# The low-order parts of the down weights: subtracted on VectorE instead of GpSimd

**Trace summary.** The page is one execution under the profiler, slowest core; times in us unless marked ns, Lnnn a source line. Parts: engine busy times, 40 slices in busy tenths (PEclk is TensorE's granted clock), DMA queues, the critical chain, the costliest instruction groups (busy, mean ns, idle before and its releaser), DMA issues.

```text
span 590.0 us, 9391 instructions
## 1 busy us (share of the span) xinstructions
PE 536.1 (91%) x2960; PEld 467.1 (79%) x2960; DVE 362.8 (61%) x654; ACT 279.2 (47%) x609; POOL 234.9 (40%) x187
## 2 busy tenths in 40 slices
PE   4999893798998988989879999998999998999994
PEld 4989892698897978989867888886888886888883
DVE  2555556599899899998945455436445445544521
ACT  1333432476776777768645434434433424433321
POOL 2132331247475385564755732134222215212202
PEclk9898875698998999989979999998999998999998
DMA  8998511674564744846620542224312323210001
GB/s 295 409 397 292 179 37 54 203 253 150 179 239 152 249 160 169 270 143 218 212 74 2 164 167 97 72 101 151 104 71 99 114 71 142 76 67 0 0 0 71
DMA packets 56212, 87.08 MB, mean 148 GB/s; under 512 B 4096, under 2 KB 32768, under 8 KB 56192
## 3 DMA queue, kind: packets, MB, share of 16 engines
q1 hardware_dynamic: 53024, 80.23, 39.1%
q0 software_dynamic: 2352, 6.31, 2.9%
q10 hardware_dynamic: 816, 0.29, 0.2%
HBM read 76.32 MB, written 10.49 MB: 147 GB/s over the span
## 4 chain that ended last, share of the span: by engine, by line
PE 72%; DVE 14%; issue 6%; DMA 3%; ACT 2%; DVEq 1%; POOL 0%; POOLq 0%; ACTq 0%; SPq 0%
PE up_ps L853 8%; PE up_ps L854 8%; PE up_ps L855 8%; PE acc_ps L853 7%; PE acc_ps L854 7%; PE acc_ps L855 7%; PE acc_ps L860 6%; DVE h_two L711 5%; DVE w_lo L609 5%; PE up_ps L860 4%; PE y_ps L792 4%; PE acc_ps L861 3%; PE sc_ps L761 2%; PE rt_ps L813 2%; DMA cap_i<-capacity 2%
## 5 line engine op out<-in xcount | busy, mean ns | idle before, releaser
L364 POOL TENSOR_TENSOR w_lo<-stage_dn,w_hi 128x512 fp32r<-128x512 f32 x112 | 161.9, 1456 | 183.4 <-ACT w_hi L451 175.6
L609 DVE TENSOR_TENSOR w_lo<-stage_up,w_hi 128x512 fp32r<-128x512 f32 x112 | 112.3, 1003 | 0.0
L734 DVE TENSOR_TENSOR act_out<-up_ps,act_out 128x512 f32<-128x512 f32 x48 | 33.2, 691 | 124.7 <-ACT act_out L521 124.7
L521 ACT ACTIVATE act_out<-up_ps 128x512 f32<-128x512 f32 x48 | 28.7, 598 | 154.9 <-PE up_ps L855 154.9
L860 PE MATMUL acc_ps<-h_two,w_hi 128*128 128x432 f32 x256 | 86.7, 388 | 13.5 <-DVE h_two L711 13.0
L860 PE MATMUL up_ps<-x_two,w_hi 128*128 128x432 f32 x256 | 86.7, 387 | 1.9 <-DVE x_two L684 1.4
L853 PE MATMUL up_ps<-mid_hi,w_lo 128*128 x192 | 78.7, 410 | 8.1 <-DVE h_two L742 5.0
L855 PE MATMUL up_ps<-mid_hi,w_hi 128*128 x192 | 78.4, 408 | 0.0
L854 PE MATMUL up_ps<-mid_lo,w_hi 128*128 x192 | 78.3, 408 | 0.0
L853 PE MATMUL acc_ps<-w_hi,h_two 128*128 128x512 f32 x192 | 75.6, 394 | 0.0
L854 PE MATMUL acc_ps<-w_lo,h_two 128*128 128x512 f32 x192 | 75.5, 393 | 0.0
(11 more groups left out here) (113 smaller groups left out, 772.1 us busy)
## 6 DMA issues: line engine op xcount, KB each, us to landing
stage_up<-w SPq DMA_DIRECT2D x32, 512.0 KB, 4.0
stage_dn<-w SPq DMA_DIRECT2D x32, 512.0 KB, 4.8
stage_up<-w_in SPq DMA_DIRECT2D x24, 512.0 KB, 3.4
stage_dn<-w_out SPq DMA_DIRECT2D x24, 512.0 KB, 4.5
qkT_in<-qkT SPq DMA_DIRECT2D x12, 512.0 KB, 7.2
kv_in<-kv SPq DMA_DIRECT2D x12, 512.0 KB, 8.0
rows<-expert_rows SPq DMA_DIRECT2D x18, 256.0 KB, 2.7
expert_rows<-zeros SPq DMA_DIRECT2D x8, 512.0 KB, 12.6
```

The source lines that it names most:

```text
L364: nc.gpsimd.tensor_tensor(ring_half(w_lo, ring, half), src, ring_half(w_hi, ring, half).bitcast(F32), ALU.subtract).then_inc(dn_lo_done, 1)
L521: nc.scalar.activation(act_out[:, f % 2, :], up_ps[:, f % 2, :], ACT.Sigmoid).then_inc(sig_done, 1)
L609: nc.vector.tensor_tensor(ring_half(w_lo, ring, half), src, ring_half(w_hi, ring, half).bitcast(F32), ALU.subtract).then_inc(lo_done, 1)
L734: nc.vector.tensor_tensor(act_out[:, f % 2, :], up_ps[:, f % 2, :], act_out[:, f % 2, :], ALU.mult).then_inc(silu_done, 1)
```

**Timings so far.**

| | us |
|---|---|
| median of 3 runs | 591.22 |
| profiled execution, its own time | 591.79 |
| profiled execution, span | 590.0 |
| TensorE busy | 536.1 (91%) |
| VectorE busy | 362.8 (61%) |
| ScalarE busy | 279.2 (47%) |
| GpSimd busy | 234.9 (40%) |

**Computes.**

```python
# attention: B=2, H=8, S=768, D=64
for t in range(S):
    state = gamma * state + einsum('bhd,bhe->bhde', k[:, :, t], v[:, :, t])
    y[:, :, t] = scale * einsum('bhd,bhde->bhe', q[:, :, t], state)
# experts: 1536 tokens x 512, 8 experts, 1024 hidden; one expert per token, up to `capacity` tokens each
h = maximum(einsum('ecd,edf->ecf', disp, w1), 0.0)
y = einsum('ecf,efd->ecd', h, w2)
out[i] = gate_w[i] * y[expert_idx[i], pos[i]]
# dense: 512 -> 2048 -> 512
h = x @ w_in
out = (h / (1 + exp(-h))) @ w_out
```

**Modification.** The subtraction of the down half moves from GpSimd's program to VectorE's. On VectorE it follows the low half of `h_two` in each step of the expert stage and of the dense stage, and the up half in the last three tiles of the attention. It takes the same operands and signals the same semaphore. It has no wait of its own: the up half of the same piece, earlier on the same engine, waited for both high parts. GpSimd keeps the additions into `mid_lo` and its indirect transfers.

```diff
@@ GpSimd
-            def split_dn_lo(slot, n):
-
-                parts, ring, u = piece(slot)
-                pool.wait_ge(hi_done, n)
-                src, half = parts[1]
-                nc.gpsimd.tensor_tensor(ring_half(w_lo, ring, half), src,
-                                        ring_half(w_hi, ring, half).bitcast(F32), ALU.subtract
-                                        ).then_inc(dn_lo_done, 1)
-
             for t in range(TILES):
                 decay_values(t)
                 if t >= 3:
                     file_rows(t - 3)
-                if t >= TILES - LO_AHEAD:
-                    split_dn_lo(t - TILES + LO_AHEAD, t - TILES + LO_AHEAD + 1)
...
             with pool.Fori(0, n_pass) as p:
-                for f in range(STEPS1):
-                    if f == 3:
-                        col = pool.value_load(table[0:1, bass.ds(p, 1), 2], min_val=0, max_val=TOKENS)
-                    split_dn_lo(f + LO_AHEAD, STEPS1 * p + f + LO_AHEAD + 1)
-
+                col = pool.value_load(table[0:1, bass.ds(p, 1), 2], min_val=0, max_val=TOKENS)
                 for i in range(2):
...
             with pool.Fori(0, BLOCKS) as b:
-                for f in range(STEPS2):
-                    n = base + STEPS2 * b + f + LO_AHEAD + 1
-                    if f + LO_AHEAD < STEPS2:
-                        split_dn_lo(f + LO_AHEAD, n)
-                    else:
-                        with pool.If(b < BLOCKS - 1):
-                            split_dn_lo(f + LO_AHEAD, n)
@@ VectorE
+            def split_dn_lo(slot):
+
+                parts, ring, u = piece(slot)
+                src, half = parts[1]
+                nc.vector.tensor_tensor(ring_half(w_lo, ring, half), src,
+                                        ring_half(w_hi, ring, half).bitcast(F32), ALU.subtract
+                                        ).then_inc(dn_lo_done, 1)
+
...
                 if t >= TILES - LO_AHEAD:
                     split_lo(t - TILES + LO_AHEAD, t - TILES + LO_AHEAD + 1)
+                    split_dn_lo(t - TILES + LO_AHEAD)
...
                                                    ).then_inc(h_lo_done, 1)
+                    if f < STEPS1 - 1:
+                        split_dn_lo(f + LO_AHEAD)
                     if f == STEPS1 - 2:
                         split_lo(f + LO_AHEAD + 1, STEPS1 * p + f + LO_AHEAD + 2)
+                        split_dn_lo(f + LO_AHEAD + 1)
...
                                             h_two[:, f % HBUF, 0, :].bitcast(F32), ALU.subtract).then_inc(h_lo_done, 1)
+                    if f + LO_AHEAD < STEPS2:
+                        split_dn_lo(f + LO_AHEAD)
+                    else:
+                        with dve.If(b < BLOCKS - 1):
+                            split_dn_lo(f + LO_AHEAD)
```

More of the change, by code:

```diff
@@ L398, in _ @@
             pool.wait_ge(out_free, 16)
-            base = STEPS1 * n_pass
             with pool.Fori(0, BLOCKS) as b:
-                for f in range(STEPS2):
-                    n = base + STEPS2 * b + f + LO_AHEAD + 1
-                    if f + LO_AHEAD < STEPS2:
-                        split_dn_lo(f + LO_AHEAD, n)
-                    else:
-                        with pool.If(b < BLOCKS - 1):
-                            split_dn_lo(f + LO_AHEAD, n)
                 pool.wait_ge(out_free, 64 * b + 16)
```

**Effect.** New time over old: 0.9658, so faster.

The kernel after the change takes 570.53 us (median of 4 runs, 569.77 to 571.13) against 590.73 us before (4 runs, 587.82 to 593.58). The ratio is 0.9658, with a 95% interval of 0.9608 to 0.9707: about 20 us less.

The account below looks back on a forecast made before the run. The prediction took TensorE and VectorE together to bound the expert passes, TensorE after the change. Sum: 591 - 15 (passes) - 1 (last stage) + 1 (routing part) = 576 us, range 568 to 584.

Parts of the forecast that it names:

- The slow row of 1.51 us: Expert passes: an h_two remainder, otherwise 0.41 us, said to lie inside a down-half subtraction of GpSimd.
- what was stretched: Expert passes: VectorE rows fall back to short durations, 467 ns per up half and 605 ns per remainder, 8.6 us a pass.
- 5.4 us of new work: Expert passes: eight added subtractions of 0.68 us on VectorE in each pass.
- TensorE would then be the bound: Expert passes: bound by TensorE and VectorE together before; with VectorE needing less, TensorE's rows become the bound.
- 15 us over eight passes: Expert passes: total gain counted, from the 13.0 us of h_two waits and a few us of issue gaps.
- the 13.0 us that TensorE waited for `h_two`: Expert passes: all of TensorE's waits for h_two, 13.0 us, were to come back.
- a few us of small gaps: Expert passes: small issue gaps that come with a late VectorE, a few us, were to come back.
- VectorE's saving: Expert passes: VectorE needs about 3.2 us less of a pass, which takes 23.6 us.
- GpSimd's two additions at the head of each pass: Expert passes: the two mid_lo additions a pass stay on GpSimd and still hold VectorE there; no size given.
- the term that failed: Last (dense) stage: TensorE has no slack to lose to VectorE, busy only about half of it; 1 us gain.
- Three more subtractions on VectorE: Routing part before the passes: 2 us more on VectorE, half of it hidden, so 1 us loss.
- The other side: Slow durations are VectorE's own; 64 subtractions of about 1.1 us land on it, kernel near 640 us; slower: 0.05.

**Why the prediction was right, and where it was wrong.**

**The main cause.** VectorE and GpSimd do not run side by side when both read from SBUF in the way these subtractions do. Before the change VectorE's subtraction of an up half took 1147 ns on average in the passes and the low half of `h_two` 1015 ns; with GpSimd's subtractions gone they took 808 and 418 ns, and the kernel 570.5 instead of 590.7 us. With the whole change kept and GpSimd subtracting between buffers that nobody used, the time rose to 607.1 us, although no result was waited for. With GpSimd filling the same buffer, which reads nothing, it stayed at 569.8 us. So the 20 us came from GpSimd's silence, not from earlier or better-ordered low parts.

In the rows the wait lasts until GpSimd's instruction is over: in the passes before the change a 0.68 us subtraction that starts 0.12 to 0.16 us after GpSimd's takes 1.68 to 1.73 us, and beside two GpSimd subtractions of 2.52 us together one took 3.29 us and ended 0.55 us after them. The Trainium skill says this in SBUF — State Buffer, section Who interferes with whom: a VectorE instruction with two SBUF inputs contends with a GpSimd instruction that reads SBUF, and whichever comes first blocks the other for the whole of it. The traces agree where one instruction meets one: VectorE's was held when it started clearly later, and where the two started together (218.22 and 218.21 us) VectorE's took its 0.68 us and GpSimd's 1.83 instead of 1.28. (The slow row of 1.51 us behind it, which the prediction placed inside GpSimd's instruction, begins inside it and ends 0.29 us after it.) The row of 3.29 us does not fit the order: by its recorded start it began 0.22 us before GpSimd's pair and was held all the same, and no run shows why.

**The passes.** The prediction took back what was stretched, 8.6 us a pass, against 5.4 us of new work, and held that TensorE would then be the bound; it counted 15 us over eight passes, the 13.0 us that TensorE waited for `h_two` and a few us of small gaps. The passes gave 14.4 us by the traces, and with the passes alone moved the kernel took 576.8 us against 588.7 beside it. The bound is shown as well: with nobody making the low part of the down weights VectorE is busy 28 instead of 36 of 40 us, and a pass is only 0.16 us shorter. Three details were off. VectorE's saving, 3.2 us by the prediction, was 2.2 us a pass (from 37.27 to 36.24 us busy in 40 us, which is 22.0 to 19.8 us a pass). The sum took back the stretch of all eight up halves, though the text kept GpSimd's two additions at the head of each pass, and the first up half still takes 1.72 us there. And the waits did not all come back: 4.1 of the 13.0 us stayed. The passes still gave nearly 15 us because TensorE's busy time for the same 1089 matmuls fell too, from 177.2 to 172.1 us, which the prediction had no term for; as the next paragraph shows, part of that is luck with the clock.

**The clock in the passes.** In the kernel before, three of the seven passes between mid_lo additions took 24.3 us and four 23.6 us; 0.7 us each is what dips of the granted clock may have cost. With only the dense stage moved, the clock was at 1.00 through 120 to 280 us and all seven passes took 23.6 us; against that trace the passes of the whole change are 12.6 us shorter. So about 2 of the 14.4 us are the clock of one profiled execution, and the other 12 to 13 need no clock.

**The dense stage: the term that failed.** The prediction said that TensorE had no slack to lose to VectorE there, since VectorE is busy only half of the stage, and took 1 us. It gave 8.4 us by the traces; with this stage alone moved the kernel took 581.8 us against 588.7 beside it. The average hid two short stretches. At each block boundary GpSimd came late from issuing the output transfers and subtracted back to back; VectorE's subtraction took 3.29 us; `h_two` came late; and TensorE waited 2.5 us, where it waits 0.3 us at most after the change. That is 2.2 us of the 3.8 that a boundary lost. The other 1.6 us are the clock: after the wait it stood at 0.50 (1.2 GHz) for three microseconds, with matmuls starting 0.43 us apart and not 0.23. With the passes alone moved TensorE stood still at both boundaries, and at the one where the clock stayed at 1.00 behind it only 2.2 us were lost. So 7.6 of the 8.4 us are two boundaries. The remaining 0.8 us lie at the start of the stage, where TensorE stands still for 3.1 us before and after the change; the granted clock behind it was at 0.50 for about six microseconds before and for about three after, which would account for them. TensorE's waits in this stage, 5.0 us in two pieces of 2.5, stand in the trace of the kernel before and contradict the 1 us.

**The attention.** Three more subtractions on VectorE were put down as 1 us of loss. In the two traces the passes start 1.9 us later (110.59 against 108.72 us), but this start scatters whatever the kernel does there, from 106.31 to 112.32 us over the eight traces. With the change and a fill or a copy added on GpSimd, VectorE has the same three subtractions and the passes start at 108.32 and 106.31 us; with nobody making them they start at 110.99 us. No loss is shown.

**The other side.** Had the slow rows been VectorE's own, the kernel would have gone to about 640 us. They were not: the same engine makes 680 ns subtractions all through the passes now.

**The total.** 576 us was forecast, 570.5 measured. The passes were sized right to 1 us, in part by luck; the dense stage, put at 1 us, gave 7 us more and is the gap.

**What to carry to other kernels.**

Before work is shared out to GpSimd, compare the short and the long rows of the same VectorE instruction, and look at what GpSimd does during the long ones; here it paid to take from GpSimd the subtractions that read SBUF, and a full VectorE with 112 more instructions was faster than a helped one. Read the waits of the bottleneck engine by stage, even in a stage where the other engines look idle: two boundaries of 3.8 us stand in no average. A wait of TensorE can cost more than its length, since the clock may fall with it: behind three of four waits of 2.5 us it did.

**What was not expected of the hardware.**

- Only some VectorE instructions are held. With GpSimd making spare subtractions beside it, the sum with one operand in PSUM kept 413 ns, while instructions of the same size with both inputs in SBUF went from 418 to 561 ns on average or, in the kernel before, to 1015 ns.
- GpSimd is held too. One of its subtractions took 1.83 us where it started with a VectorE subtraction that was through in 0.68 us, and 1.28 us without one before it.
- A fill on GpSimd (0.53 us, no input) held VectorE not at all: 810 and 418 ns for its two kinds of instruction, and 569.8 us in all. A copy with one input did: 625 ns for the low half of `h_two`, and 581.4 us.
- The same standstill of TensorE does not always cost the same. Of four at block boundaries (2.46 to 2.52 us; two in the kernel before, two with only the passes moved), three were followed by about three microseconds at half the clock. The fall began 1.3 us after TensorE had begun again, at once, and during the standstill; behind the fourth (2.46 us) the clock stayed at 1.00.
